# Reordering the hand-over from the expert stage to the last MLP: transposes, weight splits and slice splits

### What is the reference?

```python
x = attention(q, k, v)                  # (2304, 512)
logits = x @ phi                        # (2304, 32)
slot_out = experts(softmax(logits, 0).T @ x)   # (32, 512), 8 experts of 4 slots
y = softmax(logits, 1) @ slot_out       # (2304, 512)
h = y @ w_in                            # w_in (512, 2048)
return maximum(0.01 * h, h) @ w_out     # w_out (2048, 512)
```

### What was edited?

On TensorE the transposes `combine_T(3)` move ahead of `project(0)`. On ScalarE the rounding of the first weight block moves ahead of all slice splits and that of the second ahead of the first copy of `h`; the splits of slices 2, 3 and 4 move back. On VectorE the first weight block's low part moves ahead of the first leaky operations, and the splits of slices 3 and 4 move back. No instruction is added or taken away.

```diff
 # TensorE
+            pe.wait_ge(c_hi_done, 3)
+            pe.wait_ge(c_lo_done, 3)
+            combine_T(3, C_BANK[3])
 ...
             project(0)
-            pe.wait_ge(c_hi_done, 3)
-            pe.wait_ge(c_lo_done, 3)
-            combine_T(3, C_BANK[3])
             project(1)
 # ScalarE
             (copies of soT)
+            split_w_first(0)
 ...
                 split_g(0)
                 split_g(1)
-                split_w_first(0)
-                split_g(2)
-                split_g(3)
+                split_w_first(1)
                 act.wait_ge(h_done, 1)
                 (copies of h and roundings of g, block 0)
-                split_g(4)
+                split_g(2)
                 copy_h(1)
-                split_w_first(1)
+                split_g(3)
                 round_g(1)
                 copy_h(2)
                 split_w(1)
                 round_g(2)
+                split_g(4)
                 split_g(5)
 # VectorE
                 split_g(0)
                 split_g(1)
+                split_w_first(0)
                 (leaky, block 0)
                 split_g(2)
-                split_w_first(0)
                 lower_g(0)
-                split_g(3)
                 leaky(1)
                 split_w_first(1)
+                split_g(3)
                 lower_g(1)
-                split_g(4)
                 leaky(2)
                 split_w(1)
                 lower_g(2)
+                split_g(4)
                 split_g(5)
```

### What did one profiled run look like?

How to read it: one execution, slowest core, us unless ns; L and a number is a source line. 1 busy time by engine, 2 the same in 40 slices (tenths; PEclk the granted TensorE clock), 3 DMA queues, 4 the chain that set the end, 5 groups by cost and what they waited for, 6 DMA issues and landing times.

```text
span 388.2 us, 9358 instructions
## 1 busy us (share of the span) xinstructions
PE 378.8 (98%) x3515; PEld 289.4 (75%) x3515; DVE 220.1 (57%) x763; ACT 195.3 (50%) x527; POOL 11.9 (3%) x46
## 2 busy tenths in 40 slices
PE   5999999999999999999999999999999999999996
PEld 4788878868885334477788888888888888888885
DVE  6676665665665265198856444644454454445443
ACT  4788778768772012487653344334334334334431
POOL 1200000000000100011000000000000000000000
PEclk9999999999999999999999999999999999999999
DMA  7698797778999999990001000200020002002002
GB/s 251 226 335 317 253 311 264 258 302 285 380 394 386 385 387 385 386 377 14 3 0 61 23 0 1 83 0 0 2 82 0 3 6 75 2 0 82 2 1 81
DMA packets 27213, 62.09 MB, mean 160 GB/s; under 512 B 2080, under 2 KB 2592, under 8 KB 27168
## 3 DMA queue, kind: packets, MB, share of 16 engines
q1 hardware_dynamic: 27024, 61.33, 43.9%
q10 hardware_dynamic: 144, 0.16, 0.1%
HBM read 56.77 MB, written 4.72 MB: 158 GB/s over the span
## 4 chain that ended last, share of the span: by engine, by line
PE 96%; DVE 1%; ACT 1%; DMA 1%; issue 1%; DVEq 0%; ACTq 0%
PE bank L861 11%; PE bank L863 10%; PE bank L862 10%; PE bank L533 7%; PE turned L557 6%; PE bank L590 6%; PE turned L861 6%; PE turned L863 6%; PE turned L862 6%; PE bank L579 5%; PE bank L846 4%; PE turned L788 4%; PE bank L763 4%; PE turned L607 3%; PE bank L872 2%; DMA qk<-in_q_dram 1%
## 5 line engine op out<-in xcount | busy, mean ns | idle before, releaser
L1456 DVE SCALAR_TENSOR_TENSOR g_sb<-bank,h_sb 128x384 f32<-128x384 f32 x93 | 51.8, 557 | 93.0 <-ACT h_sb L1132 92.8
L1132 ACT COPY h_sb<-bank 128x384 f32<-128x384 f32 x93 | 44.5, 479 | 117.3 <-PE bank L846 117.1
L861 PE MATMUL bank<-w_hi,g_hi 128*128 128x512 f32 x180 | 70.9, 394 | 0.1
L863 PE MATMUL bank<-w_hi,g_lo 128*128 128x512 f32 x180 | 70.9, 394 | 0.0
L862 PE MATMUL bank<-w_lo,g_hi 128*128 128x512 f32 x180 | 70.5, 392 | 0.0
L958 ACT ACTIVATE prob<-prob,row_min 128x192 f32<-128x192 f32 (+1 forms) x144 | 52.0, 440 | 3.9 <-DVE row_min L1210 3.9
L1463 DVE TENSOR_TENSOR g_lo<-g_sb,g_hi 128x384 fp32r<-128x384 f32 x93 | 51.0, 548 | 0.1
L1137 ACT CAST g_hi<-g_sb 128x384 fp32r<-128x384 f32 x93 | 48.0, 516 | 0.5 <-DVE g_sb L1456 0.5
L966 ACT COPY probT<-turned 128x384 f32<-128x384 f32 (+1 forms) x76 | 33.4, 443 | 21.3 <-PE turned L557 20.2
L533 PE MATMUL bank<-qk 64*64 64x192 f32 (+2 forms) x576 | 36.6, 331 | 4.3 <-DMA qk<-in_q_dram 3.9
L861 PEld LDWEIGHTS bank<-w_hi,g_hi 128*128 128x128 f32 x180 | 33.8, 188 | 9.3 <-DVE g_lo L1463 1.9
(11 more groups left out here) (169 smaller groups left out, 435.2 us busy)
## 6 DMA issues: line engine op xcount, KB each, us to landing
slot<-in_moe_w_dram SPq DMA_DIRECT2D x22, 1024.0 KB, 8.4
slot<-in_moe_w_dram SPq DMA_DIRECT2D x5, 2048.0 KB, 14.7
v<-in_v_dram SPq DMA_DIRECT2D x16, 325.0 KB, 4.3
qk<-in_q_dram SPq DMA_DIRECT2D x15, 288.0 KB, 4.4
qk<-in_k_dram SPq DMA_DIRECT2D x15, 288.0 KB, 4.8
slot<-in_moe_w_in_dram SPq DMA_DIRECT2D x4, 1024.0 KB, 14.3
slot<-in_moe_w_out_dram SPq DMA_DIRECT2D x8, 512.0 KB, 11.9
out_dram<-o_sb SPq DMA_DIRECT2D x5, 768.0 KB, 3.6
```

Of the source, the lines that this page charges most:

```text
L861: nc.tensor.matmul(acc, hi, w_hi[:, f, :], start=(f == 0), stop=False)
L863: last = nc.tensor.matmul(acc, lo, w_hi[:, f, :], start=False, stop=(f == FT - 1))
L1132: nc.scalar.copy(h_sb[:, f % 2, :], bank[6 + f % 2][:, 0:GW]).then_inc(h_copied, 1)
L1456: nc.vector.scalar_tensor_tensor(out=g_sb[:, f % 2, :], in0=bank[6 + f % 2][:, 0:GW], scalar=0.01, in1=h_sb[:, f % 2, :], op0=ALU.mult, op ...
```

### How long did it take before?

| what | value |
|---|---|
| median of three runs | 389.98 us (388.62 to 390.43) |
| profiled execution, its own time | 389.98 us |
| its span | 388.2 us |
| TensorE matmul busy | 378.8 us, 98% of the span |
| VectorE busy | 220.1 us, 57% |
| ScalarE busy | 195.3 us, 50% |
| TensorE in the chain that ended last | 96% |
| granted TensorE clock | 0.9 or more in every slice |

### Did it help?

The kernel now needs 0.59% more time.

The changed kernel took 391.50 us (median of 20 runs, 389.74 to 394.72), the kernel before 389.04 us in the same comparison (20 runs, 387.85 to 391.42). The ratio is 1.0059, 95% interval 1.0042 to 1.0077: the change costs about 2.3 us (1.6 to 3.0).

What follows compares the result with a forecast made beforehand. The prediction took TensorE, busy nearly always, as the bound, with VectorE the second limit. Late slices cost 2.2 us, less 0.5 regained, gave +1.7 us: 391.6 us, range 389.9 to 392.9.

Steps and rivals of the forecast that it cites:

- Up 3 at +1.5 us and up 4 at +2.2 us: Up matmuls of slices 3 and 4: slices split later on VectorE, so they come at 169.6 (before 168.05) and 172.8 (170.63).
- The transposes cover nothing there, and all comes 0.65 us later.: Last batch's transposes, 0.66 us, moved ahead of the first projection, no longer cover a wait; first up matmul about 0.65 later.
- The weight split leaves VectorE's queue behind the first product, but the later start takes as much.: Early weight splits use idle ScalarE and VectorE time; the 0.69 us freed is taken by the chain's later start.
- TensorE gets back some 0.5 us, in waits for VectorE that it had later.: After the late up matmuls, TensorE recovers some 0.5 us of the 2.2 us delay from its later waits for VectorE.
- The sum: Whole kernel: 2.2 us lost less 0.5 regained gives +1.7 us, once, the other groups being unchanged.
- The strongest counter-case: First blocks: moving weight splits out shortens lowered-operand waits more than late slices cost, VectorE being the real limit; 389.2 us.

### Why was the prediction right in its cause, and which of its terms were off?

Positions here are counted, in one trace of each kernel, from the first of eight small matmuls right ahead of the changed code, since the part before them varies from run to run. "Up f" is the matmul that makes `h` for slice f of the first token group; "the loss" is how much later up 9 comes than in the kernel before, behind the changed code. It is 2.10 us for the changed kernel.

**The main cause.** The change splits slices 3 and 4 of `G` later in VectorE's queue than the up matmuls need them. VectorE carries out its queue in the written order and is full there, busy for 2.91 of the 3 us from 168 to 171, and an up matmul of these slices cannot start before its slice is split by VectorE and doubled by GpSimd. In the changed kernel TensorE stands still for 1.14 us ahead of up 3 and 0.27 us ahead of up 4, for the doubling. With slices 3 and 4 alone put back in the changed kernel, the loss was 0.35 us instead of 2.10. Of these 1.75 us about 0.3 belong to a transfer that came earlier in that run, and 1.5 to the slices. From the other side, in the kernel before, slice 4 alone, moved in VectorE's queue behind 2.33 us of other work, lost 1.54 us, and slice 3 alone, moved behind 1.25 us of work, lost 0.89. With both late, and slices 2 to 4 late on ScalarE too, the loss was 1.94 us; part of that came through slice 2, for which VectorE waited 0.65 us. That holds from both sides: the cause is the place of slices 3 and 4, and slice 4 weighs most.

**Up 3 at +1.5 us and up 4 at +2.2 us.** The prediction added the durations in the new order. Measured: +1.93 and +2.14 us. Up 3 was 0.4 us short, and 0.32 us of that is one term: its doubling on GpSimd, 0.29 us in the kernel before, took 0.61, since it fell beside a subtraction of VectorE. Up 4 agrees to within 0.1 us, and that is partly luck: the start's delay was taken at 0.65 us for the transposes, which is too much, and a wait of ScalarE for the weights, which the prediction does not have, made up for part of it. In a run of the changed kernel with slice 3 moved one place ahead in VectorE's queue, which leaves the work ahead of slice 4 the same, that wait was 0.4 us shorter and up 4 came at +1.92.

**"The transposes cover nothing there, and all comes 0.65 us later."** Right in sign, too large. Up 0 came 0.48 us later in the changed kernel. With the transposes alone moved it came 0.19 us later, and the loss was 0.44 us. Two things were missed. The first projection came 0.46 us later, not 0.65, since part of the transposes' 0.63 us overlaps the small matmuls ahead of them and the projection. And up 0 had slack: before, slice 0 was split at about 163.5 us (VectorE's three operations start at 162.89, and the two of slice 0 take about 0.6), while TensorE, in order, got to it only at 163.81, behind the second projection. A delay of the data by 0.46 us uses up these 0.3 us first. The other 0.29 us of the changed kernel's 0.48 came from the wait just named: the early weight split heads ScalarE's queue and waited 1.08 us for its transfer, in the profiled run of after; with slices 3 and 4 put back that wait was 0.61 us, and up 0 came at +0.19.

**"The weight split leaves VectorE's queue behind the first product, but the later start takes as much."** Roughly so: early weight splits and transposes together, with slices 3 and 4 back in place, leave a loss of 0.35 us, the transposes alone 0.44. A difference of 0.09 us is all that the early weight splits can be seen to win. What they free in VectorE's queue is not used: in the changed kernel VectorE is busy for 2.14 instead of 2.88 us from 165 to 168, and stands still 0.65 us for slice 2's high part and 0.21 us for the second copy of `h`. And they cost at the start, where the 0.69 us subtraction now stands between up 0's copy and its first leaky operation: from up 0 to the first product it takes 1.75 us with them and slices 3 and 4 in place, 1.54 in the kernel before.

**"TensorE gets back some 0.5 us, in waits for VectorE that it had later."** It got back 0.04 us between up 4 and up 9 (+2.14, +2.10). At the last matmul the difference is +1.82, but the stretch from up 9 on varies by 0.7 us among traces of the same code, so this shows no gain. There was next to nothing to get back: in the kernel before, TensorE is busy for 21.89 of the 22 us from 168 to 190. This is the term that made the sum too small.

**The sum.** 1.7 us was predicted. The traces show 2.10 us; the times show 2.3 us with an interval of 1.6 to 3.0, which holds both. The agreement of 391.6 us predicted with 391.5 measured is partly luck: the three-run median of before that the sum started from, 389.98 us, was 0.94 us above its median in the longer comparison, and the sum was short by 0.4 us on the traces and 0.6 on the medians. Within 0.5% had been called the likeliest outcome, with 0.56; the ratio 1.0059 lies just outside it, with an interval (1.0042 to 1.0077) that reaches inside.

**The strongest counter-case** was that VectorE is the real limit and early weight splits would shorten the waits for the lowered operand. VectorE is indeed full from 168 us on, but that makes the order within its queue the question, not its load: no work left the queue, only some of it moved to its start.

**What stays open.** The times do not show that the late slices are the cause; the traces do. With slices 3 and 4 put back the ratio to the kernel before was 1.0043 (1.0008 to 1.0077), with slices 2 to 4 alone moved back 1.0044 (1.0012 to 1.0076), and the change as a whole has 1.0059: the three intervals overlap. No run moved the weight splits alone; their 0.09 us is a difference of two runs, in one of which slice 2 was also late on ScalarE, and the wait for the transfer differs by up to 0.5 us between runs. No run has slices 3 and 4 late on VectorE with ScalarE untouched.

### What carries over to other kernels?

Where a full in-order queue feeds several consumers, give each item the time at which its consumer needs it, including every hop behind it, and sort the queue by that; an item whose consumer stands in the critical engine goes ahead of longer work with slack, and here two such items of 0.29 us, put behind 1.25 and 2.33 us of other work, cost TensorE 0.89 and 1.54 us, each alone. The delay of the consumer is roughly the work put ahead less the slack that it had (0.42 and 0.96 us), and more where a hop behind the item gets slower, as slice 3's doubling did by 0.32 us. Moving filler work away from a wait that it covers can cost less than its duration where the waiting instruction had slack: 0.44 us for transposes of 0.63 here. And read positions from an anchor in the same trace when the difference, here 2 us, is smaller than what the code ahead of it varies by, here 3.5 us.

### What did the runs show of the hardware?

GpSimd's doubling, 64x128 from SBUF to SBUF, takes 0.28 to 0.30 us when VectorE's instruction beside it reads one operand from PSUM (as the leaky operation does) or when there is none, and 0.61 to 0.74 us when VectorE is subtracting two operands from SBUF. In the changed kernel with slice 3's split one place ahead the doubling began at 170.04 us, 0.10 us into a subtraction of 0.69 us, and ended 0.15 us behind it; in the changed kernel it began at 168.29, 0.10 us into a subtraction of 0.56 us, and ended again 0.15 us behind it. Starts and ends on GpSimd are rough in a profile, but the up matmul that waits for the doubling started 0.05 to 0.06 us after the recorded end both times. The kernel before shows it too, for slice 2, beside the weight subtraction that runs from 165.63 to 166.32 us, so it could have been read before the change:

```profile
165.73 0.74 POOL L511 CAST g_stack<-g_stack 64x128 fp32r<-64x128 f32 x1 [1.52 <-DVE g_stack L1395]
```

The Trainium skill, page "SBUF — State Buffer", section "Who interferes with whom", says it in one sentence: "A DVE instruction with two SBUF inputs contends with a GpSimd instruction that reads SBUF". The traces here agree: 0.61 and 0.74 us against 0.29.
